# GpSimd issues the gathers of an expert's noise rows behind six groups of its first products

### Which function is being tuned?

```python
order = np.argsort(-flat)                 # first layer: every expert takes cap = 384 tokens
for e in range(E):
    mask = assigned == e
    h = np.maximum(x[mask] @ w1[e], 0.0)
    out[mask] = h @ w2[e]
...
logits = x @ w_gate                       # second layer
noise_scale = np.log1p(np.exp(x @ w_noise))
noisy_logits = logits + noise_scale * noise
top2 = np.argpartition(-noisy_logits, 2, axis=1)[:, :2]
...
out[mask] += top2_w[mask, k, None] * (h @ w2[e])
```

### What was edited?

For the first six experts GpSimd waits, behind the token rows, until the sixth of the eight groups of the same expert's first products is done (`s1_ready` counts those groups, `FT` is 8). Only then does it issue the three noise gathers. For the last two experts they stay where they were. In the loop over the steps this wait is met near the end of the step in which the token rows came.

```diff
@@ -379,6 +379,9 @@
                     pool.indirect_dma_start(out=xg[:, c % TPE, :], out_offset=None, in_=x_dram[:, :],
                                             in_offset=bass.IndirectOffsetOnAxis(ap=token_of[:, c:c + 1], axis=0),
                                             bounds_check=N - 1, oob_is_err=False).then_inc(gathered[c % TPE], 16)
+                if e < E - 2:
+
+                    pool.wait_ge(s1_ready, e * FT + 6)
                 for c in range(e * TPE, (e + 1) * TPE):
                     pool.indirect_dma_start(out=noise_g[:, c, :], out_offset=None, in_=moe2_noise[:, :],
                                             in_offset=bass.IndirectOffsetOnAxis(ap=token_of[:, c:c + 1], axis=0),
                                             bounds_check=N - 1, oob_is_err=False).then_inc(noise_in if e < E - 1 else noise_last, 16)
```

### What does the profiler show before the change?

The page is one execution under the profiler, slowest core; times in us unless marked ns, Lnnn a source line. Parts: engine busy times, 40 slices in busy tenths (PEclk is TensorE's granted clock), DMA queues, the critical chain, the costliest instruction groups (busy, mean ns, idle before and its releaser), DMA issues.

```text
span 1325.2 us, 27799 instructions
## 1 busy us (share of the span) xinstructions
PE 1232.8 (93%) x9680; PEld 1097.4 (83%) x9680; DVE 914.5 (69%) x1818; ACT 571.9 (43%) x1224; POOL 285.0 (22%) x346
## 2 busy tenths in 40 slices
PE   7999982399999999999999999999999999999997
PEld 6888872287787877888898998989999899999986
DVE  4777766887887977865697666667666666666662
ACT  4666650133233232434424554445445444554441
POOL 4000000202202012030213332423233232332422
PEclk9999995589999999999999999999999999999999
DMA  7778844433332432454306133233333423344210
GB/s 145 168 168 167 165 105 171 150 129 105 111 120 64 142 127 72 144 176 134 110 18 206 56 104 128 74 102 101 123 133 115 152 73 110 97 127 135 87 43 13
DMA packets 174298, 154.65 MB, mean 117 GB/s; under 512 B 105117, under 2 KB 137885, under 8 KB 174240
## 3 DMA queue, kind: packets, MB, share of 16 engines
q1 hardware_dynamic: 151552, 102.83, 27.7%
q0 software_dynamic: 16128, 44.56, 11.0%
q10 hardware_dynamic: 6560, 6.49, 1.4%
HBM read 206.13 MB, written 33.75 MB: 181 GB/s over the span
## 4 chain that ended last, share of the span: by engine, by line
issue 37%; PE 37%; DVE 10%; POOL 9%; DMA 3%; ACT 2%; another core or an unknown queue 1%; POOLq 1%; DVEq 0%; ACTq 0%
PE bank L769 8%; PE bank L789 7%; DMA out<-result,token_now 3%; PE bank L645 3%; POOL partial L421 3%; POOL out L431 3%; PE bank L654 2%; PE bank L633 2%; POOL held L401 2%; PE bank L1001 2%; PE bank L669 2%; POOL x L405 2%; PE bank L1028 2%; PE bank L715 1%; PE bank L754 1%
## 5 line engine op out<-in xcount | busy, mean ns | idle before, releaser
L572 DVE TENSOR_TENSOR w_part<-w_sb,w_part 128x1024 fp32r<-128x1024 f32 x280 | 341.6, 1223 | 98.7 <-ACT w_part L566 90.9
L566 ACT CAST w_part<-w_sb 128x1024 fp32r<-128x1024 f32 x280 | 290.7, 1046 | 205.9 <-PE bank L1028 151.8
L1001 PEld LDWEIGHTS bank<-x2T,w_part 128*128 128x128 f32 x2688 | 326.3, 192 | 4.6 <-DVE x2T L1558 1.6
L1001 PE MATMUL bank<-x2T,w_part 128*128 128x256 f32 x2688 | 327.9, 283 | 1.8 <-DVE x2T L1558 1.8
L1028 PE MATMUL bank<-w_part,h2T 128*128 128x512 f32 x1344 | 312.6, 391 | 0.0
L1028 PEld LDWEIGHTS bank<-w_part,h2T 128*128 128x128 f32 x1344 | 250.2, 188 | 51.0
L789 PE MATMUL bank<-w_part,hT 128*128 128x512 f32 x576 | 157.4, 411 | 3.8 <-DVE w_part L572 3.8
L769 PE MATMUL bank<-xgT,w_part 128*128 128x384 f32 x768 | 146.8, 344 | 0.9 <-DVE xgT L1222 0.9
L1913 ACT ACTIVATE h2T<-bank 128x512 fp32r<-128x512 f32 x112 | 66.9, 597 | 179.2 <-PE bank L1001 141.6
L379 POOL DMA_INDIRECT xg<-x_dram,token_of x24 | 29.5, 1230 | 515.9 <-DVE token_of L1258 275.9
L769 PEld LDWEIGHTS bank<-xgT,w_part 128*128 128x128 f32 x768 | 134.0, 191 | 2.9 <-DVE xgT L1222 1.4
(11 more groups left out here) (281 smaller groups left out, 1305.4 us busy)
## 6 DMA issues: line engine op xcount, KB each, us to landing
w_sb<-in_moe_w SPq DMA_DIRECT2D x280, 512.0 KB
k_in<-in_k SPq DMA_DIRECT2D x32, 240.0 KB
v_in<-in_v SPq DMA_DIRECT2D x32, 240.0 KB
q_in<-in_q SPq DMA_DIRECT2D x32, 192.0 KB
x_dram<-x_sb SPq DMA_DIRECT2D x32, 192.0 KB, 3.1
out<-zeros SPq DMA_DIRECT2D x1, 6144.0 KB, 19.6
y_dram<-y_sb ACTq DMA_DIRECT2D x24, 256.0 KB, 2.0
x<-y_dram,slot_now POOLq DMA_INDIRECT x56
```

The lines of the kernel that those rows point to most:

```text
L566: scalar.copy(split_part(0, c), raw_part(c)).then_inc(hi_ready[c], 1)
L572: nc.vector.tensor_tensor(split_part(1, c), raw_part(c), split_part(0, c).bitcast(F32), ALU.subtract).then_inc(lo_ready[c], 1)
L1001: last = nc.tensor.matmul(bank[2 + g % 2][:, at:at + TILE], w1_part[a][:, kt, f * P:(f + 1) * P], x2T[b][:, kt, :], start=(f % 2 == 0 and ...
```

### How fast was the old version?

| | |
|---|---|
| median of 3 runs | 1330.71 us (1327.81 to 1332.73) |
| profiled execution, its own time | 1327.07 us |
| its span in the profile | 1325.2 us |
| mean granted TensorE clock | 0.966 |
| TensorE matmuls, busy | 1232.8 us (93%) |
| VectorE, busy | 914.5 us (69%) |
| ScalarE, busy | 571.9 us (43%) |
| GpSimd, busy | 285.0 us (22%) |

### What happened to the run time?

The kernel now needs 0.59% less time.

The kernel takes 1321.33 us after the change (median of 5 runs, 1320.48 to 1322.84), against 1328.39 us before in the runs beside it: a ratio of 0.9941, 95% interval 0.9927 to 0.9955. It is 7.1 us faster. The prediction had 1327.5 us, and a gain of 3.2 us from a starting time of 1330.7 us.

The account below looks back on a forecast made before the run. TensorE was taken to bound the stretch, at about 53 us a step; of 5.6 us freeable (1.11 us in each of five steps) it took 3.2 us: 1330.7 - 3.2 = 1327.5 us, range 1321.0 to 1334.5.

Parts of the forecast that it names:

- What bounds the stretch: First-layer assignment steps: TensorE sets the time, about 53 us a step; its idle time is short waits for VectorE's threshold search.
- The gathers as the cause of VectorE's 2 us: Ahead of the sixth comparison of counts: if noise gathers cause VectorE's 2.0 us idle, moving them frees 5.6 us.
- a store of ScalarE or a late signal: Rival causes of the idle time at the sixth comparison: second product's store or a late signal; then nothing moves.
- The sum: Five steps: about 1.11 us freed in each, 5.6 us, of which a little over half, 3.2 us, was taken.
- another cause: Stall at the sixth comparison comes from the second product's store or a late signal, so moving the gathers gains nothing.
- The hedge of 2.4 us: Part of the 5.6 us over five steps not counted as gain; the forecast took only 3.2 us.
- The way to the other side: Stall follows the gathers into the next search's first round, 2 us in each of six steps: 1342.7 us at worst.
- The 1338 us: Forecast time if the stall follows the gathers into the first round and half of it is hidden.

### Why was the prediction right in its mechanism and too small in its sum?

**Main cause.** GpSimd issued an expert's three gathers of 32-byte noise rows back to back while VectorE was about to wait for a signal of TensorE (the sixth count of the threshold search). VectorE could act on that signal only 1.95 us behind the third gather's issue: it sat idle for 2.0 us (0.25 us without noise gathers) and TensorE for 1.1 us in each of five steps, and in two of them TensorE's clock fell to about half right after. With no noise gathers for the first six experts the five steps took 250.6 us; with three gathers at the old place 260.0 us, at the new place 252.5 us. The change so took away 7.5 of 9.4 us in these steps; the whole span is 6.1 us shorter, and the medians differ by 7.1 us.

**What bounds the stretch: right.** The prediction said that TensorE sets the time of a step of the first layer, about 53 us, and that short waits for the search are its idle time. The arrival of the noise was on no path, and GpSimd had room: its next token gather still waits 14.3 us for its token list after the change.

**The gathers as the cause of VectorE's 2 us: right, and now shown.** The prediction had it as an "if", beside a store of ScalarE or a late signal. With the store issued 7.7 us later and the gathers left alone, the kernel took 1328.49 us against 1328.69, and the stall was 1.84 to 1.91 us. With a fourth gather issued behind the three it grew to 3.45 us and the kernel took 1341.85 us. With only the third gather moved it shrank to a delay of 0.3 us that the step doesn't feel, and the kernel took 1319.65 us. One reading was a little off: the prediction had the count done before VectorE's idle time began, but its last matmul ended at 413.81 us, 0.2 us into it.

**The sum: the step that failed.** The prediction freed "about 1.11 us in each of five steps, 5.6 us", and took "a little over half" of it, 3.2 us, as a hedge against another cause; 7.1 us were measured. It had given 0.20 to a gain of over 0.5%, which is what came. Of the 6.2 us between its 1327.5 us and the measured 1321.33 us, 2.3 us are its starting time (1330.7 us, against 1328.4 us in the runs beside the change), and 3.9 us are the gain. Three terms of the gain were mis-sized:
- The stall itself cost 1.2 to 1.3 us in each of the three steps without a clock change, measured against the steps without noise gathers (52.47 - 51.22 = 1.25 us): 6.2 us in five. The 5.6 us were near it before they were halved.
- The clock had no term at all. Two steps of 54.0 us stood beside two of 52.5 us, at a granted clock of 0.97 against 1.00. Each was 1.6 us longer than the stall explains, 3.2 us in all, and this went with the stall. The stretches by step show it; the mean of the whole run, 0.966, does not. From 416.0 to 419.4 us, behind 1.1 us of idle time, the granted clock was 0.51. By the Trainium skill, TensorE: Matmul & The Clock Gate, Part 1 (What's actually happening), the clock has two states, full rate and half, and which one is granted goes by how busy TensorE has been recently. The trace agrees: 0.51 is the lower of the two.
- The new place costs 1.9 us, about 0.5 us in each of four of the five steps (51.66 - 51.19 = 0.47 us in the third). The hedge of 2.4 us was near this in size by luck: it stood for the chance of another cause, not for a cost at the new place.

6.2 + 3.2 - 1.9 makes the 7.5 us of the five steps.

**The way to the other side: half right.** The prediction feared that the stall would follow the gathers to their new place, at 2 us in each of six steps. A smaller one did: ScalarE waits 2.86 us for a group of first products (1.27 us in the kernel without noise gathers), until 1.4 us behind the third gather. But TensorE has products to go on with there, VectorE is in a long chain of its own, and a step pays 0.5 us at most rather than 2: TensorE waits 0.47 us for VectorE ahead of the next count, and not at all in the kernel without noise gathers. (The 1338 us that the prediction gave for this way with half of it hidden is a slip: 1330.7 + 6.0 is 1336.7 us.) The fear was right for another place: with all three gathers put behind the search of the same step, TensorE waited 2.47 us for a result of VectorE (0.84 us without noise gathers), three of five steps had the slow clock, and the kernel took 1332.04 us, slower than before.

**What the change did not need.** One gather less in the row was worth as much as moving all three: the five steps took 250.67 us that way and 252.48 us after the change.

### What carries over to other kernels?

A wait of the same length at the same place in every step, with no releaser that the profile can name, is worth following back to whatever else is issued in those microseconds, GpSimd's small gathers among them, even where nothing that waits depends on them. Try to break a row of such gathers, or put it where the engines have work that waits for no signal of TensorE; "later" alone can be worse. Before a stall is priced, look at the granted clock of the stretch behind it, step by step: here the clock was a third of the price (3.2 of 9.4 us).

### What did the runs show of the hardware?

- Rows of two to four gathers of 128 x 32 bytes from GpSimd, issued 1.3 to 1.8 us apart, delayed signals of TensorE to VectorE, and rows of three also signals to ScalarE. From the first matmul of the sixth count to VectorE's comparison it took 0.79 us without such gathers, 1.09 and 1.20 us behind two of them (two kernels), 2.57 us behind three and 4.02 us behind four. The comparison then came 1.77, 1.88, 1.95 and 2.10 us behind the last gather's issue.
- Not every signal near such a row was held: in the kernel before, ScalarE's copy of the gating products, whose last matmul ended at 413.12 us, ran at 413.81 us, 0.1 us behind the third gather's issue. That is 0.7 us behind the matmul, as in the kernel without noise gathers (410.34 and 411.02 us).
- The stall is not a lack of DMA bandwidth. In the kernel before, the 16 DMA engines moved nothing from 414.9 to 415.3 us, while VectorE waited. The last gather's traffic shows from 415.3 to 415.6 us, at 16 GB/s or less, and the comparison starts at 415.62 us. With the fourth gather that traffic shows from 423.2 to 423.6 us, and the comparison starts at 423.75 us. Behind two gathers the comparison came as the second one's traffic began (414.32 us, traffic from 414.3 to 414.6 us).
- By the Trainium skill, DMA: Bandwidth & Descriptors, section Anatomy of one DMA — SWDGE (gpsimd) path, a DMA issued from GpSimd has a fixed part of about 2.0 us, most of it completion. The profile gives a landing time for the fourth gather alone, 2.3 us behind its issue (median of six), and the signal held there came through at 2.10 us, near the row's completion. At the two other places the held signals came 1.4 to 1.7 us behind the last issue. By what path one holds up the other was not tried and stays open. Whether one such gather alone holds a signal stays open too. In the kernel with the third gather alone behind the search, ScalarE's copy of a second product, which waits for TensorE, started 1.3 us behind it with no idle time ahead of it.
- Three gathers of 2 KB rows in a row did not do it there: in the kernel before, a vote at 410.56 us reached VectorE at 410.77 us, 1.0 us behind the third token gather's issue.
- VectorE's signals to itself were not held: after the change its chain of small operations goes on at 0.2 us each from 441 to 443 us, while ScalarE waits for TensorE.
- The slow stretches of TensorE's clock went with its idle time. Where TensorE lost less than 0.9 us at a time in these places, none of five steps had one (four kernels); with 0.9 to 1.2 us lost in the sixth round two of five had one (two kernels), with 2.5 us lost behind the search three of five, and with 2.6 us lost in the sixth round five of five.
